# Spreading the value products of a clustered attention over all slots

## The diff under test

The four-pass product of an odd chunk moves one slot later, into an even slot; the three-pass product of an even chunk keeps its odd slot and stands there alone. So slot n multiplies chunk n-1, and chunk 11 of a pair falls into slot 0 of the next. There are two rough units in every slot instead of one and three alternately. A head's last chunk signals after each half of the queries, so that ACT can take each half as it ends. `probs` are used in turn by n // 2, the last pair has a third buffer. ACT copies the heads after its exponentials, and its mask and high-part copies are spread over slots 1, 2, 3 and 8. DVE starts the divisions one slot later.

```diff
--- before.py
+++ after.py
@@ -268,6 +268,12 @@
 
         return 1 if isinstance(p, int) and p == 0 else 0
 
+    def whole_probs(n, cut):
+
+        if cut:
+            return probs[n // 2 % 2]
+        return (probs[0], vones[0][0][:, :, :].rearrange("p c d -> p (c d)"), probs[1])[n % 3]
+
     def units_of(p, n, back):
 
 
@@ -278,7 +284,7 @@
         elif first:
             counts = [3, 4, 3, 3, 2, 3, 2, 3, 2, 3, 1, 2]
         else:
-            counts = [1, 3] * (SLOTS // 2)
+            counts = [2] * SLOTS
         begin = sum(counts[:n])
         return [(0, UNITS - own + m) if m < own else (1, m - own) for m in range(begin, begin + counts[n])]
 
@@ -318,7 +324,7 @@
 
         def next_v(p, i):
 
-            sp.wait_ge(head_ready, 2 * p)
+            sp.wait_ge(head_ready, 4 * p)
             sp.sem_inc(loads_begun, 1)
             load_v(p + 1, i)
 
@@ -502,7 +508,7 @@
         step(PAIRS - 2, 1, PAIRS // 2 - 1, False)
         for n in range(N_W1):
             cut(n)
-        pool.wait_ge(head_ready, 2 * PAIRS)
+        pool.wait_ge(head_ready, 4 * PAIRS)
         for n in range(N_W1, N_WV):
             cut(n)
         pool.wait_ge(z_ready, NBLK * PPB)
@@ -531,18 +537,17 @@
                 act.wait_ge(parts_act, 4 * q - 2)
             act.activation(onehot_t[:, :], turned_onehots(q), ACT.Copy).then_inc(onehot_t_ready, 1)
 
-        def key_masks(q, i):
-            act.wait_ge(onehot_t_ready, q + 1)
-            if not (isinstance(q, int) and q < 2):
-                act.wait_ge(scores_ready, GIVEN + 2 * SLOTS * (q - 1))
-            for h in range(2):
-                g = KG[h]
-                act.activation(k1[i][h][MASK1[h]:MASK1[h] + G, :], onehot_t[g:g + G, :], ACT.Copy).then_inc(parts_act, 1)
-
-        def key_high2(i):
-            for h in range(2):
-                act.activation(k2[i][h][(1 - h) * D:(2 - h) * D, :], kraw[i][h * D:(h + 1) * D, :],
-                               ACT.Copy).then_inc(parts_act, 1)
+        def key_masks(q, i, h):
+            if h == 0:
+                act.wait_ge(onehot_t_ready, q + 1)
+                if not (isinstance(q, int) and q < 2):
+                    act.wait_ge(scores_ready, GIVEN + 2 * SLOTS * (q - 1))
+            g = KG[h]
+            act.activation(k1[i][h][MASK1[h]:MASK1[h] + G, :], onehot_t[g:g + G, :], ACT.Copy).then_inc(parts_act, 1)
+
+        def key_high2(i, h):
+            act.activation(k2[i][h][(1 - h) * D:(2 - h) * D, :], kraw[i][h * D:(h + 1) * D, :],
+                           ACT.Copy).then_inc(parts_act, 1)
 
         def max_rows(q, i, h):
             act.wait_ge(maxrow_ready, 2 * q + h + 1)
@@ -560,12 +565,12 @@
                     act.activation(whole[n // 2 % 2][:, cols], score, ACT.Exp, scale=SCALE)
                     op = act.activation(phi[n // 2 % 2][:, cols], score, ACT.Exp, scale=SCALE)
                 else:
-                    op = act.activation(probs[n % 2][:, cols], score, ACT.Exp, scale=SCALE)
+                    op = act.activation(whole_probs(n, cut)[:, cols], score, ACT.Exp, scale=SCALE)
                 op.then_inc(probs_ready, 1)
 
         def keep_head(p, i, h, half):
 
-            act.wait_ge(head_ready, 2 * p + h + 1)
+            act.wait_ge(head_ready, 4 * p + 2 * h + half + 1)
             act.wait_ge(x_ready, X_GIVEN + p - 1)
             rows, other = slice(h * D, (h + 1) * D), slice((1 - h) * D, (2 - h) * D)
             cols = slice(half * HALF, (half + 1) * HALF)
@@ -590,24 +595,20 @@
                     max_rows(q, 1 - i, 0)
 
 
-                if n == 0 and not (isinstance(p, int) and p == 0):
-                    leaving = (p - 1, 1 - i, 1)
-                else:
-                    leaving = (p, i, 0) if n == KC else None
-                if leaving:
-                    keep_head(*leaving, 0)
-                if leaving and not cut:
-                    keep_head(*leaving, 1)
                 if n < SLOTS - 1:
                     exps(p, n + 1, cut)
                 elif back:
                     exps(q, 0, cut_next)
-                if leaving and cut:
-                    keep_head(*leaving, 1)
-                if n == 0 and back:
-                    key_masks(q, 1 - i)
-                if n == 2 and back:
-                    key_high2(1 - i)
+                if n == 0 and not (isinstance(p, int) and p == 0):
+                    for half in range(2):
+                        keep_head(p - 1, 1 - i, 1, half)
+                if n == KC:
+                    for half in range(2):
+                        keep_head(p, i, 0, half)
+                if n in (1, 2) and back:
+                    key_masks(q, 1 - i, n - 1)
+                if n in (3, 8) and back:
+                    key_high2(1 - i, (3, 8).index(n))
                 if n == KC and front:
                     keep_onehots(q + 1)
                 if mixing and n == 3:
@@ -621,8 +622,10 @@
 
         MIX_SLOTS = {2: (0,), 3: (1,), 4: (2,), 7: (3, 4), 8: (5,), 9: (6, 7), 10: (8,)}
         keep_onehots(0)
-        key_masks(0, 0)
-        key_high2(0)
+        for h in range(2):
+            key_masks(0, 0, h)
+        for h in range(2):
+            key_high2(0, h)
         keep_onehots(1)
         max_rows(0, 0, 0)
         exps(0, 0, True)
@@ -796,28 +799,29 @@
         def values(p, i, n, place, half, cut):
 
             h, c = n // KC, n % KC
-            first, last = (1, KC - 2) if cut else (0, KC - 1)
-            if c == first:
+            if c == 0:
                 pe.wait_ge(head_kept, HEAD_GIVEN + 8 * p + 4 * h - 4 + 2 * half + 2)
             cols = slice(half * HALF, (half + 1) * HALF)
             dst = ps_v[:, half, 0:HALF]
-            if cut and c % 2 == 0:
+            if cut and n % 2 == 0:
                 k = n // 2
                 if n == 0 and half == 0:
                     pe.wait_ge(vparts_done, 2 * p + 2)
                 if half == 0:
                     pe.wait_ge(plo_done, KC * p + k + 1)
                 hi, lo = vhi[i][h][:, c // 2, :], vlo[i][h][:, c // 2, :]
-                pe.matmul(dst, hi, phi[k % 2][:, cols], start=False, stop=False)
+                pe.matmul(dst, hi, phi[k % 2][:, cols], start=(c == 0), stop=False)
                 pe.matmul(dst, hi, plo[k % 2][:, cols], start=False, stop=False)
-                mm = pe.matmul(dst, lo, phi[k % 2][:, cols], start=False, stop=(c == last))
+                mm = pe.matmul(dst, lo, phi[k % 2][:, cols], start=False, stop=False)
             else:
-                if n == first and half == 0:
+                if n < 2 and half == 0:
                     pe.wait_ge(v_in[i], 32 * (place + 1))
                 pe.wait_ge(probs_ready, 2 * SLOTS * p + 2 * n + half + 1)
-                mm = pe.matmul(dst, vones[i][h][:, c, :], probs[n % 2][:, cols], start=(c == first), stop=(c == last))
-            if c == last and half == 1:
+                mm = pe.matmul(dst, vones[i][h][:, c, :], whole_probs(n, cut)[:, cols], start=(c == 0), stop=(c == KC - 1))
+            if c == KC - 1:
                 mm.then_inc(head_ready, 1)
+
+        UNIT_SITES = {0: (), 1: (0,), 2: (0, 3), 3: (0, 2, 3), 4: (0, 1, 2, 3)}
 
         def step(p, i, place, back, front, cut):
 
@@ -826,19 +830,16 @@
             similarities = [(x, t) for x in range(2) for t in range(KC)] if front else []
             for n in range(SLOTS):
                 units = units_of(p, n, back)
-
-                def unit():
-                    if units:
+                sites = UNIT_SITES[len(units)]
+
+                def between(site):
+                    if site in sites:
                         ahead, m = units.pop(0)
                         rough(p + ahead, (i, 1 - i)[ahead], m)
-
-                def sim():
-
                     for _ in range(2 if n == 0 else 1):
                         if similarities and n >= sims_slot(p):
                             sims(q + 1, i, place + 1, *similarities.pop(0))
 
-                even = n % 2 == 0
                 if n == 4:
                     if front:
                         pe.wait_ge(onehot_step, 5 * (q + 1) + 2)
@@ -847,32 +848,28 @@
                     if front:
                         pe.wait_ge(q_zeroed, 2 * (q + 1) + 2)
                     max_rows(q, 0)
-                unit()
-                sim()
+                between(0)
                 for half in range(2):
                     if n < SLOTS - 1:
                         scores(p, i, n + 1, half)
                     elif back:
                         scores(q, 1 - i, 0, half)
-                    if len(units) == (2 - half if even or not cut else 3):
-                        unit()
-                    sim()
+                    between(1 + half)
                 if front and n == KC - 1:
                     masks(q + 1)
                 if front and n == 8:
                     spread(q + 1, 1)
-                if not cut:
-                    for half in range(2):
-                        values(p, i, n, place, half, False)
-                elif not even:
```

(21 more changed lines are left out.)

## The program it belongs to

```python
# attention: q, k, v are (2, 8, 768, 64), centroids (8, 16, 64), all f32
q_assign = np.argmax(np.einsum('bhsd,hcd->bhsc', q_n, c_n), axis=-1)   # q_n, k_n, c_n: rows of length 1
k_assign = np.argmax(np.einsum('bhsd,hcd->bhsc', k_n, c_n), axis=-1)
mask = q_assign[:, :, :, None] == k_assign[:, :, None, :]
scores = np.where(mask, scale * np.matmul(q, k.transpose(0, 1, 3, 2)), -1e9)
attn = np.exp(scores - np.max(scores, axis=-1, keepdims=True))
attn = attn / (np.sum(attn, axis=-1, keepdims=True) + 1e-09)
x = heads side by side of np.matmul(attn, v)                            # (2, 768, 512)
# channel mix (512 -> 1024 -> 512, squared relu, sigmoid gate)
xk, xr = mixes of x and x shifted by one token
x = sigmoid(xr @ w_r) * (np.maximum(xk @ w_k, 0)**2 @ w_v)
# token and channel layers (768 -> 256 -> 768, 512 -> 1536 -> 512)
u = x + (np.maximum(x^T @ w_tok1, 0) @ w_tok2)^T
out = u + np.maximum(u @ w_ch1, 0) @ w_ch2
```

## Where the time went without the edit

| what | number |
|---|---|
| time, median of three runs | 720.79 us |
| the profiled execution: its own time, its span | 719.03 us, 717.2 us |
| PE busy over the span | 685.8 us (96%) |
| 60 to 262 us, mostly pairs 1 to 6: PE, DVE, ACT, POOL busy of 202.0 us | 197.21, 165.15, 152.48, 153.52 us |
| 262 to 300 us, end of pair 6 and pair 7: PE busy of 38.0 us | 33.88 us |
| granted PE clock, 60 to 262 us and 262 to 300 us | 1.00 |

### Profiler output for the unedited kernel

The page is one execution under the profiler, slowest core; times in us unless marked ns, Lnnn a source line. Parts: engine busy times, 40 slices in busy tenths (PEclk is TensorE's granted clock), DMA queues, the critical chain, the costliest instruction groups (busy, mean ns, idle before and its releaser), DMA issues.

```text
span 717.2 us, 10867 instructions
## 1 busy us (share of the span) xinstructions
PE 685.8 (96%) x3739; PEld 627.7 (88%) x3739; DVE 393.1 (55%) x674; ACT 303.4 (42%) x641; POOL 260.0 (36%) x217
## 2 busy tenths in 40 slices
PE   7799999999999997978999999999999999999998
PEld 5577888878787775878999999998999999999998
DVE  5857788797979789695253453556522131130210
ACT  2357767776877865736161543303021130120210
POOL 6767777777877787340000000139100000000000
PEclk7589999999999999997999999999999999999999
DMA  7001010202010004040000000053000000000000
GB/s 223 16 30 45 23 52 17 67 0 67 17 50 0 23 1 146 30 118 0 1 0 0 0 0 1 24 198 131 1 1 23 22 0 22 22 0 33 11 11 33
DMA packets 23231, 26.16 MB, mean 36 GB/s; under 512 B 13984, under 2 KB 16800, under 8 KB 23200
## 3 DMA queue, kind: packets, MB, share of 16 engines
q1 hardware_dynamic: 23200, 25.76, 11.3%
HBM read 22.61 MB, written 3.15 MB: 36 GB/s over the span
## 4 chain that ended last, share of the span: by engine, by line
PE 84%; DVE 9%; ACT 3%; issue 2%; DMA 1%; POOLq 0%; ACTq 0%; SPq 0%; DVEq 0%
PE ps_v L818 9%; PE ps_s L926 8%; PE ps_s L927 8%; PE ps_s L928 8%; PE ps_v L926 8%; PE ps_v L927 8%; PE ps_v L928 8%; PE ps_s L793 5%; PE ps_x L767 4%; PE ps_s L794 4%; PE ps_s L730 2%; PE ps_v L811 2%; PE ps_v L813 2%; PE ps_v L812 2%; PE ps_x L926 2%
## 5 line engine op out<-in xcount | busy, mean ns | idle before, releaser
L1151 DVE TENSOR_REDUCE halfmax<-ps_x 128x1 f32<-128x384 f32 x186 | 100.6, 552 | 39.6 <-PE ps_x L767 38.0
L767 PE MATMUL ps_x<-k,q 128*128 128x384 f32 (+1 forms) x186 | 90.2, 491 | 2.1 <-POOL q L379 1.1
L463 POOL TENSOR_TENSOR plo<-whole,phi 128x768 fp32r<-128x768 f32 x42 | 79.3, 1889 | 32.7 <-ACT phi L561 28.9
L818 PE MATMUL ps_v<-probs,vones 128*128 128x384 f32 x216 | 88.8, 501 | 0.9 <-ACT sums L574 0.6
L706 ACT ACTIVATE h2h<-ps_s 128x384 fp32r<-128x384 f32 x48 | 23.6, 492 | 155.2 <-PE ps_s L928 155.2
L793 PE MATMUL ps_s<-q,k 128*128 128x384 f32 x192 | 71.9, 375 | 6.2 <-ACT q L550 4.2
L1332 DVE SCALAR_TENSOR_TENSOR h2l<-ps_s,h2h 128x384 fp32r<-128x384 f32 x48 | 26.8, 558 | 74.6 <-ACT h2h L706 74.6
L794 PE MATMUL ps_s<-q,k 97*128 97x384 f32 (+1 forms) x192 | 65.6, 342 | 0.0
L928 PE MATMUL ps_v<-h2h,c2l 128*128 128x384 f32 x192 | 64.1, 334 | 0.0
L926 PE MATMUL ps_s<-uh,c1h 128*128 128x384 f32 x192 | 64.1, 334 | 0.0
L927 PE MATMUL ps_s<-ul,c1h 128*128 128x384 f32 x192 | 64.1, 334 | 0.0
(11 more groups left out here) (173 smaller groups left out, 1766.2 us busy)
## 6 DMA issues: line engine op xcount, KB each, us to landing
stage<-in_w_ch SPq DMA_DIRECT2D x8, 768.0 KB, 4.4
qraw<-in_q_t SPq DMA_DIRECT2D x8, 384.0 KB, 3.3
kraw<-in_k_t SPq DMA_DIRECT2D x8, 384.0 KB, 4.0
vones<-in_v SPq DMA_DIRECT2D x16, 192.0 KB, 2.9
out_t<-result SPq DMA_DIRECT2D x16, 192.0 KB, 1.9
stage<-in_w_k SPq DMA_DIRECT2D x4, 512.0 KB, 3.6
stage<-in_w_v SPq DMA_DIRECT2D x4, 512.0 KB, 3.4
stage<-in_w_tok SPq DMA_DIRECT2D x2, 768.0 KB, 4.7
```

The lines of the kernel that those rows point to most:

```text
L463: pool.tensor_tensor(plo[k % 2][:, :], whole[k % 2][:, :], f32(phi[k % 2][:, :]), ALU.subtract).then_inc(plo_done, 1)
L767: pe.matmul(rough_bank(q, n), q1[i][h][r, t * P:(t + 1) * P], k1[i][h][r, half * HALF:(half + 1) * HALF], start=True, stop=True).then_inc( ...
L818: mm = pe.matmul(dst, vones[i][h][:, c, :], probs[n % 2][:, cols], start=(c == first), stop=(c == last))
L1151: dve.tensor_reduce(halfmax[:, n // 2, n % 2:n % 2 + 1], rough_bank(q, n), AX.X, ALU.max).then_inc(halfmax_ready, 1)
```

## Forecast, written ahead of the run

PE was taken as the limit through pairs 1 to 6, with 4.8 us idle to win. Terms -4.0 - 0.4 + 1.4 = -3.0 us, and -0.2 us in the last pair, gave 717.6 us, range 715.6 to 720.6 us.

## On the chip

Slower: a run takes 0.72% more time than it did.

After the change the kernel takes 726.18 us (median of four runs, 725.29 to 727.48) against 721.04 us before (four runs, 720.73 to 721.61). The ratio is 1.0072, 95% interval 1.0054 to 1.0089. The profiled execution of after has a span of 723.5 us, the one of before 717.2 us.

The account below looks back on a forecast made before the run.

Parts of the forecast that it names:

- TensorE is the limit and only its idle time can be won: Pairs 1 to 6: PE busy 197.21 of 202.0 us, its work stays, only 4.8 us idle can be won.
- The waits for ScalarE's maximum rows and for exponentials go, 4.0 us: Short even slots: twelve waits for maximum-row copies (2.6 us) and six for exponentials (1.4 us), nearly all 4.0 us goes.
- Half of the 0.8 us of waits for maxima goes: Pairs 1 to 6: PE's 0.8 us wait for a maximum on DVE perhaps halves, -0.4 us.
- GpSimd's low parts cost 0.2 us in each of seven pairs, 1.4 us: Chunk 8's three-pass product: cover 0.42 - 1.64 + 1.2, about zero; 0.2 us waiting allowed in each of seven pairs, +1.4 us.
- The last pair gains 0.2 us: Last pair: exponentials get a slot more, the chain through DVE's divisions and maximum stays, -0.2 us.
- The rival that I named: POOL's chain starts no earlier; chunk 8 waits 1.22 us in seven pairs, 8.5 against 4.8 us; slower by over 0.2%: 0.10.

## Review

### Why the prediction was wrong

The main cause: the changed kernel leaves TensorE no slack against GpSimd, and the time that GpSimd's subtractions take now holds TensorE in two ways. The three-pass products start earlier against their low parts, and waits for these came up (none before, 2.0 us recorded after, between 60 and 262 us). And a VectorE operation with two inputs in SBUF that begins during a GpSimd operation ends only after it. The last step of the choice of clusters (the one-hot) now falls inside a subtraction just ahead of maxima that TensorE needs, ends 0.4 us after it and takes 1.23 us in place of 0.54 us on average; the waits for maxima grew from 0.8 to 3.7 us. With these subtractions replaced by single one-operand multiplications, less than half as long (0.83 in place of 1.83 us), the changed kernel took 714.60 us in place of 726.18 us, while the kernel before with the same replacement took 721.07 us in place of 721.04 us. GpSimd's subtractions cost 11.6 us with the change and nothing in all without it, and without them the change gains 6.5 us. In the six pair periods in the middle of attention the replacement was worth 8.4 us with the change and 0.4 us without it.

How much goes by each way is open. With two one-operand multiplications for each subtraction, nearly as long together, the changed kernel took 722.53 us: the waits for maxima fell from 3.7 to 1.1 us, those for low parts rose from 2.0 to 4.6 us, and the six periods were only 1.0 us shorter. Moving one step of GpSimd ahead (724.98 us) or VectorE's choice of clusters earlier (724.87 us) removed one kind of wait each and brought others.

- **TensorE is the limit and only its idle time can be won.** TensorE is the limit: the pages show PE at 96% both times. That its own work stays is only roughly so: for the same 1017 products its recorded busy time in the six periods was 189.45 us before, 190.62 us after, and 191.57 us in the kernel before with two rough units in every slot.
- **The waits for ScalarE's maximum rows and for exponentials go, 4.0 us.** The waits went as foreseen: none was left between 60 and 262 us. What that is worth is not settled. A recorded wait of 0.21 us moves the next start by 0.36 us, which makes about 8.0 us of waiting with the maxima in the six pair periods, and in them the change gained 5.1 us where GpSimd was kept short. But two rough units in every slot, as the only change to the kernel before, took all recorded waits from 4.8 to 0.7 us, and gained only 1.2 us there and nothing clear of noise in all (719.74 us).
- **Half of the 0.8 us of waits for maxima goes.** This is the step that failed. I took VectorE as a queue with the same work and asked only when TensorE would need it, not what VectorE would meet. In place of 0.4 us less, the waits grew to 3.7 us recorded, about 7.1 us from start to start in the six periods. The one-hot step slid 1.5 us against the transpose of slot 4, into GpSimd's subtraction, and took 1.23 us on average in place of 0.54 us. The last chunk of a pair also ends a slot later, so the divisions start in the slots of the choice, while VectorE stood idle for 1.16 and 1.30 us in slots 0 and 1 of pair 5. Moving the divisions to later slots gave 737.93 us, with TensorE's wait of 0.8 us or more at the start of slot 5 still there, so they are not what holds it. Moving the choice of clusters earlier let the one-hot run in 0.55 us and took that wait away, but the kernel still took 724.87 us, with waits of other kinds. The even spread of rough units is innocent: alone in the kernel before it gave 719.74 us.
- **GpSimd's low parts cost 0.2 us in each of seven pairs, 1.4 us.** The mechanism was right, the term was undersized: 2.0 us recorded and about 3.2 us from start to start, 1.1 us of it at chunk 2 of pair 6 alone. The rival that I named was that TensorE would wait 1.2 us for the low part of chunk 8 in each of seven pairs, which gives 724.5 us. The time came near it, at 726.18 us, but by another way: chunk 8 waited in three pairs, 0.3 to 0.5 us each.
- **The last pair gains 0.2 us.** Wrong: the wait for its maxima grew from 1.60 to 3.02 us. Three of VectorE's multiplications took 1.7 to 2.6 us each there (0.29 us elsewhere) while GpSimd split weights, in subtractions of 3.5 us. This is read from the traces, and it need not come from the new order: the kernel before with GpSimd's attention subtractions replaced had the same 3.02 us, so which multiplications meet a split depends on small shifts of time.

What stays open is why going back to one and three units costs 11 us with the moved products. The trace shows VectorE's subtraction for the next queries drawn out to 2.4 us, waits of 2.1 to 2.2 us behind it in five pairs, and half the clock behind some of them, but no run took that one meeting away.

### What to carry to other kernels

When a kernel runs close to its limit on TensorE, a change that only reorders it must be judged by what each helper engine will be doing at the new times, not by each engine's share of busy time (VectorE 54%, GpSimd 36% here). Look first for helper operations whose lengths vary from one occurrence to the next. Where VectorE's work with two SBUF inputs can begin during an operation of GpSimd, a shift of 1 us can double its length, and the longer GpSimd's operation, the more it can cost. An experiment that keeps GpSimd's operations but makes them short shows what a schedule is worth when GpSimd does not bind; keep their total length and cut them in two, and the two ways (late results, held neighbour) begin to come apart. Do not read a recorded wait as time to be won: here it moved the next start by more than itself, and yet removing 4.1 us of recorded waits gave back 1.2 us.

### What the runs showed of the hardware

- VectorE's operations with two inputs in SBUF that began during a GpSimd operation ended a fixed time after it: the one-hot 0.40 to 0.42 us, the 64x768 subtraction 0.80 to 0.83 us, in all ten kernels, whether GpSimd read one operand or two. The one-hot took 0.55 us free, 1.22 us and 1.96 us under a subtraction, 1.18 us under a one-operand multiplication. Where VectorE began first, GpSimd's subtraction was the one drawn out (2.2 us in place of 1.8 us). VectorE's reductions from PSUM (552 ns on average before and after) and its reciprocals (947 and 945 ns) did not change. The Trainium skill, GPSIMD Engine Reference, section Key points, says that GpSimd shares its SBUF interfaces with VectorE and contends with VectorE instructions that have two SBUF inputs; these rows agree.
- GpSimd's subtraction of 128x768 took 1.83 us and the one-operand multiplication of the same tile 0.83 us. The Trainium skill, GPSIMD Engine Reference, section Engine selection, names two-input elementwise work as about two times slower there than on VectorE and one-input work as near line rate; the ratio of 2.2 between the two forms on GpSimd itself agrees in kind.
- A wait of TensorE of about 2 us was followed by a lower clock in some cases and not in all. In the changed kernel with one and three units, behind a wait of 2.08 us and behind one of 2.09 us, busy us of each engine, then the granted clock, DMA share and GB/s:

```profile
131.90:133.80 1.90, 1.90 (x6) 1.90 (x7) 1.77 (x5) 0.49 (x1) 1.55 (x3) 0.50 0.00 0
204.70:206.50 1.80, 1.80 (x8) 1.52 (x9) 1.68 (x5) 0.87 (x2) 1.45 (x3) 1.00 0.00 0
```

  Behind the first, TensorE ran at 0.50 of full speed (1.2 GHz) for the next products, which then stood 0.32 us apart in place of 0.18 us; behind the second it stayed at full speed. In the changed kernel, with no wait recorded over 1.2 us between 60 and 262 us, the granted clock was 1.00 there.
